# Identity transposes on TensorE, a shorter logit and slot sequence, and another order of the w_out parts

## The diff under test

TensorE transposes the identity into an unused bank at seven places. Of the last batch, three of the four logit products run during the last attention step, into bank 2, and the turned global rows are copied by ScalarE instead of VectorE. The fold product moves from behind the last slot product to its middle, and `d_exp` is signalled before the copy of the logits. The raw parts of w_out take slots 7 and 8 and their high parts slots 9 and 10; the transfers of w_in and w_out alternate from the first on. The splitting of w_out is done in halves, and VectorE's first half subtraction stands ahead of its first gate copy. Half of piece 8 (a w1 weight of 2 MB) is issued two units before the end of attention. The three buffers for v are laid out in another order.

```diff
--- before.py
+++ after.py
@@ -99,7 +99,8 @@
         q_sb = [put(f"q_sb{i}", [128, SL]) for i in range(QB)]
         k_sb = [put(f"k_sb{i}", [128, KW]) for i in range(KB)]
         qg_sb = [put(f"qg_sb{i}", [128, 2, 2 * SG]) for i in range(2)]
-        v_sb = [put(f"v_sb{i}", [128, NWIN, 128]) for i in range(VB)]
+        v_of = {i: put(f"v_sb{i}", [128, NWIN, 128]) for i in ((NU - 3) % VB, (NU - 2) % VB, (NU - 1) % VB)}
+        v_sb = [v_of[i] for i in range(VB)]
         p_sb = [put(f"p_sb{i}", [128, 4, WIN]) for i in range(PB)]
         pta = [put(f"pta{i}", [128, SL]) for i in range(PB)]
         xgT = at("xgT", [128, NP, 128], F32, top[0])
@@ -127,9 +128,9 @@
         w_sb = {p: wslot(f"{p[0]}_{p[1]}", slot_of[p], [128, NC, F1] if p[0] == "w1" else [128, F1 // 128, DM])
                 for p in pieces}
         w_in = wslot("w_in", 5, [128, NC, F2])
-        w_raw = [wslot(f"w_raw{i}", 9 + i, [128, 8, DM]) for i in range(2)]
-        w_lo = [wslot(f"w_lo{i}", 9 + i, [128, 8, DM], F32R) for i in range(2)]
-        w_hi = [wslot(f"w_hi{i}", 7 + i, [128, 8, DM], F32R) for i in range(2)]
+        w_raw = [wslot(f"w_raw{i}", 7 + i, [128, 8, DM]) for i in range(2)]
+        w_lo = [wslot(f"w_lo{i}", 7 + i, [128, 8, DM], F32R) for i in range(2)]
+        w_hi = [wslot(f"w_hi{i}", 9 + i, [128, 8, DM], F32R) for i in range(2)]
         h_hi = [wslot(f"h_hi{i}", i, [128, 16, 256], F32R) for i in range(2)]
         h_lo = [wslot(f"h_lo{i}", 2 + i, [128, 16, 256], F32R) for i in range(2)]
         g_stack = at("g_stack", [96, F2], F32R, slot0 + 4 * WS)
...
@@ -191,9 +193,10 @@
             rows = slice(4 * (i % 2), 4 * (i % 2) + 4)
             return w_hi[i // 2][:, rows, :], w_lo[i // 2][:, rows, :], w_raw[i // 2][:, rows, :]
 
-        def w_low(eng, i):
-            hi, lo, raw = w_part(i)
-            eng.wait_ge(s_whi, i + 1)
+        def w_low(eng, i, half):
+            rows = slice(2 * half, 2 * half + 2)
+            hi, lo, raw = (part[:, rows, :] for part in w_part(i))
+            eng.wait_ge(s_whi, 2 * i + half + 1)
             eng.tensor_tensor(lo, raw, hi.bitcast(F32), ALU.subtract).then_inc(s_wlo[i], 1)
 
         block = ctx.enter_context(nc.Block())
@@ -241,9 +244,16 @@
             sp.wait_ge(s_scores, NU)
             weight(pieces[7])
 
+            def half_weight(p, i):
+                sp.dma_start(w_sb[p][:, 2 * i:2 * i + 2, :], t["w1"][p[1]][256 * i:256 * i + 256, :]
+                             .rearrange("(c p) f -> p c f", p=128)).then_inc(l_w[p], 16)
+
+            sp.wait_ge(s_gpv, NG - 1)
+            sp.wait_ge(s_pv, NU - 2)
+            half_weight(pieces[8], 0)
             sp.wait_ge(s_gpv, NG)
             sp.wait_ge(s_pv, NU)
-            weight(pieces[8])
+            half_weight(pieces[8], 1)
             weight(pieces[9])
 
             sp.wait_ge(s_logit, B)
@@ -277,14 +287,11 @@
                 cols = slice(512 * f, 512 * f + 512)
                 sp.dma_start(w_in[:, :, cols], t["w_in"][:, cols].rearrange("(c p) f -> p c f", p=128)).then_inc(l_win[f], 16)
 
-            in_cols(0)
-            in_cols(1)
-            sp.wait_ge(s_h1, 4)
-            out_rows(0)
-            for i in range(1, 4):
+            for i in range(4):
+                in_cols(i)
+                if i == 2:
+                    sp.wait_ge(s_h1, 4)
                 out_rows(i)
-                if i < 3:
-                    in_cols(i + 1)
             for n in range(NT):
                 sp.wait_ge(s_ys, n + 1)
                 sp.dma_start(t["y"][128 * n:128 * n + 128, :], y_sb[n % 4][:]).then_inc(y_done[n % 4], 16)
@@ -397,20 +404,28 @@
                                         skip_group_check=True)
                 ins.then_inc(s_gpv, 1)
 
+            def logit_rows(out, u):
+                hp = u % NP
+                for i in range(4):
+                    ins = pe.matmul(out[32 * i:32 * i + 32, 0:128], phi[:, hp, :], xT[u % XB][:, 128 * i:128 * i + 128],
+                                    start=(hp == 0), stop=(hp == NP - 1), skip_group_check=True)
+                return ins
+
             def logit(b):
                 if b == 0:
                     pe.wait_ge(l_late, 32)
                 pe.wait_ge(s_xts, NP * b + NP)
                 for hp in range(NP):
-                    for i in range(4):
-                        ins = pe.matmul(bank[5][32 * i:32 * i + 32, 0:128], phi[:, hp, :],
-                                        xT[(NP * b + hp) % XB][:, 128 * i:128 * i + 128],
-                                        start=(hp == 0), stop=(hp == NP - 1), skip_group_check=True)
-                if b == B - 1:
-                    pe.wait_ge(s_xgts, 1)
-                    for hp in range(NP):
-                        ins = pe.matmul(bank[5][0:32, 128:256], phi[:, hp, :], xgT[:, hp, :],
-                                        start=(hp == 0), stop=(hp == NP - 1), skip_group_check=True)
+                    ins = logit_rows(bank[5], NP * b + hp)
+                ins.then_inc(s_logit, 1)
+
+            def last_logits():
+                pe.wait_ge(s_xts, NU)
+                logit_rows(bank[2], NU - 1)
+                pe.wait_ge(s_xgts, 1)
+                for hp in range(NP):
+                    ins = pe.matmul(bank[2][0:32, 128:256], phi[:, hp, :], xgT[:, hp, :],
+                                    start=(hp == 0), stop=(hp == NP - 1), skip_group_check=True)
                 ins.then_inc(s_logit, 1)
 
             def turnl(b):
@@ -435,6 +450,9 @@
                     if b == B - 1:
                         ins = pe.matmul(bank[4][0:32, cols], d_exp[:, 4, :], xg[:, cols], start=False, stop=True,
                                         skip_group_check=True)
+                        if hp == 0:
+                            pe.wait_ge(s_sum, 1)
+                            pe.matmul(bank[7][:, 0:1], fold[:], small[:, 4:5], start=True, stop=True).then_inc(s_total, 1)
                 ins.then_inc(s_slot, 1)
 
             pe.wait_ge(s_ones, 1)
@@ -453,6 +471,10 @@
                     pv(step - 1)
                 if (b := turn_of(step, 5, 4, B - 1)) is not None:
                     turnl(b)
+                if step == NU:
+                    pe.wait_ge(s_xts, NU - 1)
+                    for u in range(NU - NP, NU - 1):
+                        logit_rows(bank[2], u)
                 if step < NU:
                     tr(2 * step + 1)
                 if (g := turn_of(step, 1, 2, NG)) is not None:
@@ -464,25 +486,32 @@
                 if (g := turn_of(step, 0, 2, NG)) is not None:
                     gqk(g)
 
+
+            def keep_warm(bank_, count):
+                for _ in range(count):
+                    pe.transpose(bank_[:, 0:128], ident[:], ident[:])
+
+            keep_warm(bank[0], 5)
             pe.wait_ge(s_go, NG)
             for hp in range(NP):
                 ins = pe.transpose(bank[6][:, 128 * hp:128 * hp + 128], xg[:, 128 * hp:128 * hp + 128], ident[:])
             ins.then_inc(s_xgt, 1)
-            logit(B - 1)
-            pe.wait_ge(s_nmax, B)
+            last_logits()
+            keep_warm(bank[0], 9)
+            pe.wait_ge(s_least, 1)
             pe.matmul(bank[7][0:1, 0:128], small[:, 0:1], ident[:], start=True, stop=True).then_inc(s_mrow, 1)
             turnl(B - 1)
             pe.wait_ge(s_mrow_s, 1)
             pe.matmul(bank[7][:, 0:1], small[0:1, 32:160], ones[0:1, 0:1], start=True, stop=True).then_inc(s_mcol, 1)
+            keep_warm(bank[0], 2)
             slot(B - 1)
-            pe.wait_ge(s_sum, 1)
-            pe.matmul(bank[7][:, 0:1], fold[:], small[:, 4:5], start=True, stop=True).then_inc(s_total, 1)
-
+            keep_warm(bank[0], 5)
             pe.wait_ge(s_acc, 1)
             for c in range(NC):
                 ins = pe.matmul(bank[3][:, SLOT * c:SLOT * (c + 1)], slot_part[:, 0, 128 * c:128 * c + 128],
                                 small[:, 160:192], start=True, stop=True)
             ins.then_inc(s_sin, 1)
+            keep_warm(bank[0], 2)
             pe.wait_ge(s_in, 1)
 
             def first(hf):
...
@@ -570,6 +599,7 @@
             pe.wait_ge(s_oTs, 2)
             gated(0)
             pe.wait_ge(s_cst, B + 1)
+            keep_warm(bank[7], 12)
 
             def up(j):
                 k, i = divmod(j, 8)
@@ -590,13 +620,14 @@
             up(0)
             up(1)
             gated(1)
+            keep_warm(bank[7], 6)
             first_up = {1: 2, 2: 3, 5: 4, 6: 5, 9: 6, 10: 7, 11: 8, 13: 9, 15: 10}
             for k, (c0, w) in enumerate(chunks):
                 for f in range(16):
                     if f % 2 == 0:
                         pe.wait_ge(s_hlo, 8 * k + f // 2 + 1)
-                    if k == 0 and f % 4 == 0:
-                        pe.wait_ge(s_wlo[f // 4], 1)
+                    if k == 0 and f % 2 == 0:
+                        pe.wait_ge(s_wlo[f // 4], f % 4 // 2 + 1)
                     for m in range(w // 128):
                         n = 2 * k + m
```

(58 more changed lines are left out.)

## The computation

```python
# attention: 4 x 8 heads, 512 local queries (window of 32 to each side) and 32 global ones, head size 64
x = attention(q_l, k_l, v_l, q_g, k_g, v_g)          # reshaped to 2176 x 512
# soft mixture of 8 experts with 4 slots each
logits = x @ phi                                     # 2176 x 32
d = softmax(logits, axis=0); c = softmax(logits, axis=1)
slot_input = d.T @ x                                 # 32 x 512
slot_out[e] = relu(slot_input[e] @ w1[e]) @ w2[e]    # w1: 8 x 512 x 1024, w2: 8 x 1024 x 512
x = c @ slot_out
# last block
h = relu(x @ w_in)                                   # 2176 x 2048
return h * h @ w_out                                 # 2176 x 512
```

## Where the time went without the edit

| | |
|---|---|
| measured time, median of 3 runs | 416.69 us (415.74 to 419.02) |
| profiled execution, its own time | 418.49 us |
| its span | 416.7 us |
| mean granted TensorE clock | 0.97 |
| TensorE matmul busy | 372.0 us (89%) |
| VectorE busy | 198.6 us (48%) |
| ScalarE busy | 179.3 us (43%) |
| hardware queue of SyncE | 71.51 MB |

### Profiler output for the unedited kernel

One profiled execution on the slowest core, in us unless ns is written; L12 is line 12 of the kernel. 1 busy time (PEld: TensorE's weight loads), 2 busy tenths in 40 slices (PEclk: granted clock), 3 DMA queues, 4 the chain that ended last, 5 costly groups with the idle time before them and its releaser, 6 DMA issues.

```text
span 416.7 us, 9455 instructions
## 1 busy us (share of the span) xinstructions
PE 372.0 (89%) x3922; PEld 275.3 (66%) x3937; DVE 198.6 (48%) x431; ACT 179.3 (43%) x512; POOL 17.5 (4%) x39
## 2 busy tenths in 40 slices
PE   2699879879887779987698999999999999999996
PEld 1376566556565543432586888888888888888885
DVE  0357547556654553521578343434344343434443
ACT  1685547376475101010776334343434343434332
POOL 2100100001000000001111000000000000000000
PEclk9999989999999958999699999999999999999999
DMA  7949977995994996999900010100001010100001
GB/s 242 396 178 357 371 275 268 351 378 202 374 365 151 353 398 230 399 387 388 385 34 0 2 50 2 50 0 27 26 0 52 0 53 0 50 2 25 28 7 68
DMA packets 29674, 72.11 MB, mean 173 GB/s; under 512 B 4544, under 2 KB 4800, under 8 KB 29632
## 3 DMA queue, kind: packets, MB, share of 16 engines
q1 hardware_dynamic: 29632, 71.51, 46.3%
HBM read 67.04 MB, written 4.46 MB: 172 GB/s over the span
## 4 chain that ended last, share of the span: by engine, by line
PE 74%; DMA 7%; DVE 6%; issue 4%; ACT 4%; SPq 4%; POOL 0%; DVEq 0%; ACTq 0%
PE bank L608 14%; PE bank L609 14%; PE bank L610 14%; PE bank L327 5%; PE bank L350 4%; PE bank L337 4%; PE bank L584 4%; DMA w_raw<-w_out 3%; PE bank L395 3%; DMA q_sb<-qT 3%; PE bank L497 2%; ACT w_hi L700 2%; PE bank L525 2%; DVE w_lo L197 2%; PE bank L321 1%
## 5 line engine op out<-in xcount | busy, mean ns | idle before, releaser
L608 PE MATMUL bank<-w_hi,h_hi 128*128 128x512 f32 x272 | 107.8, 396 | 1.6 <-DVE h_lo L979 1.4
L609 PE MATMUL bank<-w_lo,h_hi 128*128 128x512 f32 x272 | 106.7, 392 | 0.0
L610 PE MATMUL bank<-w_hi,h_lo 128*128 128x512 f32 x272 | 106.4, 391 | 0.0
L726 ACT ACTIVATE relu_sb<-bank 128x512 f32<-128x512 f32 (+1 forms) x72 | 41.3, 573 | 106.4 <-PE bank L584 106.4
L977 DVE CAST h_hi<-sq_sb 128x512 fp32r<-128x512 f32 (+1 forms) x72 | 29.6, 412 | 102.4 <-ACT sq_sb L730 102.4
L610 PEld LDWEIGHTS bank<-w_hi,h_lo 128*128 128x128 f32 x272 | 51.3, 189 | 11.2
L608 PEld LDWEIGHTS bank<-w_hi,h_hi 128*128 128x128 f32 x272 | 51.5, 189 | 11.0 <-DVE h_lo L979 2.5
L609 PEld LDWEIGHTS bank<-w_lo,h_hi 128*128 128x128 f32 x272 | 51.7, 190 | 8.1
L628 ACT ACTIVATE p_sb<-bank,stat 128x128 f32<-128x128 f32 x128 | 45.7, 384 | 9.2 <-DVE stat L751 9.2
L979 DVE TENSOR_TENSOR h_lo<-sq_sb,h_hi 128x512 fp32r<-128x512 f32 (+1 forms) x72 | 47.8, 663 | 2.5
L730 ACT ACTIVATE sq_sb<-relu_sb 128x512 f32<-128x512 f32 (+1 forms) x72 | 43.8, 608 | 2.9 <-DVE h_lo L979 0.6
(11 more groups left out here) (135 smaller groups left out, 339.7 us busy)
## 6 DMA issues: line engine op xcount, KB each, us to landing
w<-w SPq DMA_DIRECT2D x11, 2048.0 KB, 12.9
v_sb<-v SPq DMA_DIRECT2D x16, 896.0 KB, 7.4
w<-w SPq DMA_DIRECT2D x20, 512.0 KB, 11.7
k_sb<-kT SPq DMA_DIRECT2D x16, 336.0 KB, 7.1
y<-y_sb SPq DMA_DIRECT2D x17, 256.0 KB, 2.0
q_sb<-qT SPq DMA_DIRECT2D x16, 256.0 KB, 7.3
w_in<-w_in SPq DMA_DIRECT2D x4, 1024.0 KB, 14.5
w_raw<-w_out SPq DMA_DIRECT2D x4, 1024.0 KB, 14.5
```

The costliest lines, as they stand in the source:

```text
L608: pe.matmul(y[:], hh, wh, start=(f == 0), stop=False, skip_group_check=True)
L609: pe.matmul(y[:], hh, wl, start=False, stop=False, skip_group_check=True)
L610: ins = pe.matmul(y[:], hl, wh, start=False, stop=(f == 15), skip_group_check=True)
L726: act.activation(relu_sb[j % 2][:, 0:2 * w], bank[4 + j % 3][:, 0:2 * w], ACT.Relu).then_inc(s_relu, 1)
```

## Timing with the edit

New time over old: 0.9957, so close to no change.

The changed kernel takes 415.05 us (median of 22 runs, 413.0 to 420.54), the kernel before 417.87 us (22 runs, 413.43 to 421.67). The ratio is 0.9957 with a 95% interval of 0.9936 to 0.9977: faster by 0.2 to 0.6%, or 1.0 to 2.7 us, where 7 us were forecast. The gain by the ratio is smaller than the 2.8 us between the medians, because the ratio compares fast executions alone: of either kernel it leaves out those over 1.5% above the fastest. A second series gave 416.40 us (12 runs) against 418.94 us (17 runs), ratio 0.9947 (0.991 to 0.9984).

A forecast was written before the change was run, and what follows sets the result against it. It took the low-clock chain between attention and the first expert product, and the first up product's wait for w_out's cast, as bounds; 6.6 us and 1 us, taken as 7 off 416.7, gave 410 us, range 406.5 to 413.5.

The forecast's parts named there:

- the clock in the chain of small steps behind attention: Between attention and first expert product: identity transposes in waits keep 2.4 GHz instead of 1.2; next weight issue 4.7 us earlier.
- the 3.0 us: Behind attention: 2.1 us off up to the product that gathers the slots, 0.9 us in it, by clock and fold product.
- the first quarter of the first expert product: Before the next weight piece's issue: at the full clock, about 3.4 us becomes 1.7, a gain of 1.7 us.
- The 1 us behind the first up product: In the last block, 204.70 to 207 us, where the clock was low: another 1 us gained.
- The start of the last block: First up product, waiting until 201.40 us, comes at about 194.8 through one transfer less ahead and a half-size cast.
- The half weight: Late in attention: 1 MB, 2.7 us at 387 GB/s, fills the weight queue's idle time at 126 to 130 us.
- its own sum of 6.6 and 1 us: Whole kernel: 6.6 us up to the first up product, another 1 us behind it, taken as 7 off 416.7 us.

## Afterwards

### Why the prediction was wrong

The forecast was 410 us, 7 us faster. Measured is a ratio of 0.9957 to the kernel before (0.9936 to 0.9977), 1.0 to 2.7 us faster (medians 417.87 and 415.05 us). The direction was right, the size was not. Most of what the change gains, it gains as forecast by the clock in the chain of small steps behind attention. The largest loss against the forecast that the runs show is a term that it put at nothing: three logit products of the last batch, which the change places ahead of attention's last value products. They cost 1.2 and 1.75 us there in the two traces of the changed kernel, and with them moved one wait later the time behind attention was 2.2 to 2.7 us shorter.

**What made it faster: the clock in the chain behind attention.** With the transposes of the identity alone added to the kernel before, the time behind attention fell from 280.9 to 276.6 us in the traces, nearly all that the whole change gives there (276.1 and 276.6 in two traces). That is in part a balance: beside that trace the changed kernel's is 1.6 us shorter from the turned global rows to the first expert product and 1.2 us from the issue of the next weight piece to the first up product of the last block, and 1.75 us longer ahead of the turned rows. With the transposes taken out of the changed kernel the granted clock was 0.50 (1.2 GHz) from 148 to 160 us and the time behind attention was 278.2 us. The times alone can't tell these kernels apart (ratio 0.9965, 0.9921 to 1.001, with the transposes alone; 0.9976, 0.9934 to 1.0018, without any), but the mean granted clock of all runs can: 0.969 before (25 runs) and 0.965 in the changed kernel without transposes (10), 0.979 with the transposes alone (10) and 0.983 in the changed kernel (22). This part of the forecast held: up to the first expert product it said 3.0 us (2.1 up to the product that gathers the slots and 0.9 in it), and 14.68 us became 11.89; for the first quarter of the first expert product, whose end lets the next weight piece be issued, it said 1.7, and 3.71 us became 1.99 in one trace, but only 3.42 in another, where the clock fell to 0.50 at 156 us all the same. How much of the 3.0 us is the clock and how much the fold product's new place, no run separates. The Trainium skill ("TensorE: Matmul & The Clock Gate", "What's actually happening") says that the low clock is the default and activity releases it. The traces agree in the main: 0.50 behind a stretch of 0.48 us of work in two without transposes, and 1.00 through the chain in three of the six traces with them; in the other three it fell all the same.

**The term that was left out, and the main cause of the shortfall that the runs show: the three early logit products.** The prediction priced nothing for them, though the diff places them in TensorE's queue ahead of the last global value products, on which the largest logit and all behind it wait. They take 0.65 us, and in each of the four traces with them in that place another 0.3 to 1.65 us pass before the global rows are turned, all of it among the value products. From the last local value products to the turned global rows it is 4.15 us before and 5.35 and 5.90 us in the changed kernel, to save 0.27 us later. Moved into the wait right behind the value products, the same matmuls cost nothing (4.17 us), the transfers no longer slacken ahead of the next issue (297 GB/s at 158 to 160 us in one trace of the changed kernel and 53 in the other, 397 here), and the time behind attention fell to 273.9 us, 2.2 to 2.7 us less; put back behind attention altogether, to 273.6 us. Of that, 1.2 to 1.75 us are the stretch up to the turned rows; in the trace with the 2.7 us, 1.4 more are the first quarter at the low clock. The times agree: a ratio of 0.9895 (0.9851 to 0.9939, 6 runs) with the products in the wait and of 0.9833 (0.9758 to 0.9908, 4 runs) with them put back, that is 4.4 and 7.0 us, against 0.9957 and 0.9947 (0.991 to 0.9984) for the change. The second lies clear of the change's intervals, the first overlaps with both at its edge. Among all runs with a mean granted clock of 0.990 or more, the seven with the early products ahead (not all on one chip) took 413.35 to 416.39 us, and the three without 409.89 to 411.76. With them out of the way the traces give 7.0 to 7.3 us over the kernel before, the forecast's 7.

**Why they cost more than their 0.65 us.** The rest is a gap among the value products that the timeline calls "issue". The Trainium skill ("Runtime: NRT & Kernel Launch", "Instruction fetch mechanics") says that each engine streams its program in blocks by a DMA queue of its own and that this is mostly hidden. The traces show the blocks, and that here they are not hidden. A queue of kind "instruction" moves 31 packets of 16 KB in each trace, and only TensorE has so long a program (some 8000 recorded matmuls and weight loads, no other engine over 800). Up to the end of the value products TensorE has 61 "issue" gaps of 0.4 us or more in the eight traces. Every one ends 1.2 to 1.6 us after such a packet has moved, and within a trace they lie multiples of 256 recorded instructions apart, to within 3. The 24 early matmuls with their weight loads are 48 instructions. With them ahead, a block begins in the middle of the global value products, and in all four traces TensorE stands there until 1.3 to 1.5 us behind the packet; without them the same block begins 48 instructions further on, at the transposes or logit products behind, which TensorE reaches 2.0 to 3.2 us behind it. No run moved a block's start alone, so this is read from the match in time and place.

**The 1 us behind the first up product did not come.** The forecast took it from the low clock at 204.70 to 207 us. The clock is at 1.00 there now, but from the first up product to the end it is 215.3 us before and 215.4 and 215.3 after. Until 227 us the chain of work that ended last goes through a ring of ScalarE and VectorE: gate copies, a w_out part cast and subtracted, two up tiles squared and split. ScalarE's gate copies repeat every 7.85 us before (213.87 to 221.72) and every 8.03 after (213.56 to 221.59); two half casts take 2.00 us and a whole one 1.91. Halving the pieces took no work out of the ring, and a faster matmul beside it bought nothing. This is read from the two traces; no run changed the ring alone.

**The start of the last block gave what was forecast.** From the issue to the first up product 1.9 us were forecast, and 43.01 became 40.85 and 40.58. VectorE's half subtraction stood ahead of the first gate copy as expected: the gate products ended at 196.37 and the copy began at 198.25 us. No run changed the order of w_out alone; with the transposes alone the same stretch was 42.02 us, and in the changed kernel without transposes 40.17, so by these single traces the new order and the halves are worth something between 1.2 and 2.8 us.

**The half weight was read wrongly.** The forecast let half of piece 8, issued two units before the end of attention, fill the idle transfers at 126 to 130 us. It was issued at 135.46, 0.5 us behind piece 7, because SyncE takes its list in order, and the transfers stood still at 130 to 134 us (4 GB/s) in the changed kernel too. It fills a smaller hole at 140 to 144 us (200 GB/s with piece 8 loaded whole, 420 and 330 at the same distance from attention's end with the half), and the times don't tell the two apart: ratio 0.9957 for both.

**One trace of before was taken for the typical one.** Attention's last value products start anywhere from 134.93 to 140.84 us in the eight traces. The mean is 137.6 us in the six with the changed kernel's attention (one of them without the half weight) and 137.5 in the two with that of before. So the traces show no effect of the change on attention, but two of one kind, with such a spread, could not show one of 2 us either. In the four traces where it was late (138.42 us or more) the clock had fallen behind a stall of TensorE (0.50 at 96 to 98 us in both traces of the changed kernel, 1.00 there in the kernel before); in the four others it had not fallen there. The forecast also subtracted from 416.7 us, while the median time of the kernel before is 417.87, and its own sum of 6.6 and 1 us is 7.6, taken as 7. Added up, the traces say 4.3 to 4.8 us behind attention and the times say 1.0 to 2.7. The difference, some 2 to 3 us, is not explained: the stretch behind attention was traced in one execution of the kernel before, and whether its 280.9 us are typical stays open (its mean granted clock, 0.970, is that of the other runs, 0.969).

### What to carry to other kernels

Filling TensorE's waits with throwaway transposes works in most executions where a chain of small steps follows a busy stage, but put real work there first: 24 matmuls that cost 0.9 to 2.3 us ahead of the products that others wait for were free one wait later. An engine takes its queue in order, so "earlier" is only free behind the last thing that someone waits for. And before a gain of 1% is read from a pair of traces, cut both at the same instants: here attention alone varied by 6 us over eight traces, by 1.1 us between two of the same kernel.

### What the runs showed that was not expected

TensorE runs out of instructions in stretches of many small matmuls. The page of the changed kernel has the queue that brings them:

```profile
q8 instruction: 31, 0.51, 0.5%
```

The 61 gaps of 0.43 to 3.46 us in attention and the value products behind it stand where a new block begins, so a gap moves with the number of instructions ahead of it, and not with any wait. After the same ten global value products it is 0.67 us in one kernel and 1.22 us in another that has the same TensorE order, and there is none in the four kernels (that before among them) in which no logit products stand ahead of them. A gap of 1.6 to 3.5 us during attention can be followed by 3 to 8 us at 0.5 to 0.6 of the clock, or by none: behind the same gap of 1.64 us the clock is 0.50 at 96 to 98 us in the changed kernel and 1.00 in it without transposes.
